# First channel-mixing stage of a fused three-block kernel: float32 products in place of split ones, and the weight preparation re-slotted

**Profiler page.** How to read it: one execution, slowest core, us unless ns; L and a number is a source line. 1 busy time by engine, 2 the same in 40 slices (tenths; PEclk the granted TensorE clock), 3 DMA queues, 4 the chain that set the end, 5 groups by cost and what they waited for, 6 DMA issues and landing times.

```text
span 518.2 us, 8001 instructions
## 1 busy us (share of the span) xinstructions
PE 479.4 (93%) x2774; PEld 446.4 (86%) x2774; DVE 277.4 (54%) x584; ACT 242.2 (47%) x523; POOL 52.4 (10%) x97
## 2 busy tenths in 40 slices
PE   5876998999999999898999999899899999999996
PEld 5764677877999999797899999787799998899996
DVE  4148476989325433889625333798625333862221
ACT  2169557877323433786333424676533333541221
POOL 4001000232000000132000000042000000330000
PEclk9999699999999999999999999999999999999999
DMA  7732200100100100200200000000000000000000
GB/s 243 280 107 61 101 1 15 58 1 9 52 2 0 32 1 15 68 1 0 60 0 0 30 0 15 27 1 1 0 1 1 16 16 0 14 2 0 16 15 14
DMA packets 12284, 16.57 MB, mean 32 GB/s; under 512 B 1184, under 2 KB 10272, under 8 KB 12256
## 3 DMA queue, kind: packets, MB, share of 16 engines
q1 hardware_dynamic: 10656, 10.89, 6.6%
q0 software_dynamic: 1456, 5.30, 3.0%
q10 hardware_dynamic: 144, 0.00, 0.0%
HBM read 13.96 MB, written 2.23 MB: 31 GB/s over the span
## 4 chain that ended last, share of the span: by engine, by line
PE 74%; DVE 16%; issue 5%; ACT 3%; DMA 1%; POOL 1%; DVEq 0%; SPq 0%; ACTq 0%; POOLq 0%
PE bank L1075 20%; PE bank L1077 18%; PE bank L1076 18%; PE bank L1109 4%; PE bank L1145 3%; PE bank L1178 2%; DVE vn_lo L949 2%; PE bank L1132 2%; DVE bn L931 2%; PE bank L1233 2%; PE bank L1095 2%; PE bank L1234 2%; DVE k L897 2%; DVE k_lo L908 1%; DVE val L942 1%
## 5 line engine op out<-in xcount | busy, mean ns | idle before, releaser
L1075 PE MATMUL bank<-ws_hi,vn_hi 128*128 128x384 f32 (+1 forms) x384 | 128.3, 334 | 7.5 <-DVE vn_lo L949 5.8
L1077 PE MATMUL bank<-ws_hi,vn_lo 128*128 128x384 f32 (+1 forms) x384 | 126.2, 329 | 0.0
L1076 PE MATMUL bank<-ws_lo,vn_hi 128*128 128x384 f32 (+1 forms) x384 | 126.1, 328 | 0.0
L1075 PEld LDWEIGHTS bank<-ws_hi,vn_hi 128*128 128x128 f32 x384 | 72.1, 188 | 13.7 <-DVE vn_lo L949 10.9
L1076 PEld LDWEIGHTS bank<-ws_lo,vn_hi 128*128 128x128 f32 x384 | 72.2, 188 | 0.4
L1077 PEld LDWEIGHTS bank<-ws_hi,vn_lo 128*128 128x128 f32 x384 | 72.1, 188 | 0.0
L614 ACT ACTIVATE k<-bank 128x384 f32<-128x384 f32 (+1 forms) x96 | 45.0, 469 | 51.1 <-PE bank L1077 49.5
L650 ACT ACTIVATE u<-bank 128x384 f32<-128x384 f32 (+1 forms) x48 | 22.7, 474 | 74.5 <-PE bank L1077 74.3
L509 POOL TENSOR_TENSOR rstd<-mv,scalars 128x1 f32<-128x1 f32 x36 | 17.2, 478 | 365.3 <-DVE mv L935 365.3
L965 DVE TENSOR_TENSOR gt_lo<-gt,gt_hi 128x384 fp32r<-128x384 f32 (+1 forms) x48 | 25.6, 534 | 50.8 <-ACT gt_hi L525 50.7
L525 ACT ACTIVATE gt_hi<-gt 128x384 fp32r<-128x384 f32 (+1 forms) x48 | 24.3, 506 | 57.3 <-PE bank L1077 41.0
(11 more groups left out here) (122 smaller groups left out, 914.8 us busy)
## 6 DMA issues: line engine op xcount, KB each, us to landing
raw_ws<-wsT POOLq DMA_DIRECT2D x8, 544.0 KB, 5.0
kraw<-kT SPq DMA_DIRECT2D x4, 544.0 KB, 3.8
vraw<-vx SPq DMA_DIRECT2D x4, 528.0 KB, 4.3
qraw<-qT SPq DMA_DIRECT2D x8, 192.0 KB, 2.9
outT<-ob SPq DMA_DIRECT2D x8, 192.0 KB, 1.9
qraw<-qT SPq DMA_DIRECT2D x4, 160.0 KB, 2.2
outT<-ob SPq DMA_DIRECT2D x4, 160.0 KB, 2.2
raw_ws<-wsT POOLq DMA_DIRECT2D x2, 272.0 KB, 4.0
```

The lines of the kernel that those rows point to most:

```text
L1075: mm(dst, w[0], x[0], start=start, stop=False)
L1076: mm(dst, w[0], x[1], start=False, stop=False)
L1077: return mm(dst, w[1], x[0], start=False, stop=stop)
```

**Old kernel.**

| | before |
|---|---|
| median of 3 runs | 517.39 us (517.08 to 520.38) |
| profiled execution, its own time | 520.0 us |
| its span | 518.2 us |
| PE busy | 479.4 us (93%) |
| PE weight load (PEld) busy | 446.4 us (86%) |
| DVE busy | 277.4 us (54%) |
| ACT busy | 242.2 us (47%) |
| POOL busy | 52.4 us (10%) |

**Computes.**

```python
def _attn_ref(q, k, v, S1, S2):                      # 4 batches, 4 heads, 1088 tokens, 32 wide
    phi = lambda x: outer(S1 x, S2 x)                # 64 features of a token
    kv = np.einsum('bhsf,bhsd->bhfd', phi(k), v); z = np.sum(phi(k), axis=2)
    return (phi(q) kv) / (phi(q) z + 1e-06)

def _moe_ref(x, mu_k, mu_r, w_k, w_v, w_r):          # d_model 128, d_ff 1024
    x_prev = x one token earlier
    xk = mu_k * x + (1.0 - mu_k) * x_prev
    xr = mu_r * x + (1.0 - mu_r) * x_prev
    k = np.maximum(xk @ w_k, 0.0)
    v = k * k @ w_v
    r = 1.0 / (1.0 + np.exp(-(xr @ w_r)))
    return (r * v)

def _moe2_ref(x, w_in, w_spatial, b_spatial, w_out):
    h = np.maximum(x @ w_in, 0.0)
    u, v = (h[..., :512], h[..., 512:])
    v_n = (v - mean(v)) / np.sqrt(var(v) + 1e-06)
    v_s = np.einsum('ts,bsd->btd', w_spatial, v_n) + b_spatial[None, :, None]
    return (u * v_s) @ w_out
```

**Patch.** In the stages lead and first the mixed inputs `xk` and `xr` are no longer split: up and receptance multiply the float32 mixture by the float32 weight, one `matmul` call each. So `w_k` and `w_r` are split only for the later stages. The raw spatial weights are loaded into the place of their rests (`ws_lo`), so all loads are issued at once when the first values are in, with no wait for earlier preparation. The 15 preparations get new slots: 2, 3, 5, 6, 7, 10, 11, 13, 14, 15 and 17 to 21, in a new order, where `wk` and `wr` were in the stage lead and the other 13 in slots 1 to 9, 11, 13, 15 and 17.

```diff
-PREPARED = ["wk", "wr", "ws0", "ws1", "ws2", "ws3", "ws4", "win", "wout", "wv", "ws5", "ws6", "ws7", "half", "bias"]
-PREP_AT = {n + 1 if n < 8 else 2 * n - 7: name for n, name in enumerate(PREPARED[2:])}
+PREPARED = ["win", "wout", "ws0", "ws1", "ws2", "ws3", "ws4", "ws5", "ws6", "ws7", "half", "bias", "wv", "wk", "wr"]
+PREP_AT = dict(zip((2, 3, 5, 6, 7, 10, 11, 13, 14, 15, 17, 18, 19, 20, 21), PREPARED))
...
-    ws_lo = [put(f"ws_lo{s}", [P, S], F32R) for s in range(FULL)]
+    raw_ws, ws_lo = zip(*[value_and_lo(f"ws{s}", [P, S]) for s in range(FULL)])
...
+    def whole_mix(kind, g):
+
+        return kind in ("lead", "first") and g < NG
+
+    def mixed(kind, g, k):
+
+        return xr_f if k else xk_first[g - 1] if kind == "first" and g in (1, 2) else xk_f
...
         pool.wait_ge(sm["v_in"], 32)
-        for s in range(5):
+        for s in range(FULL):
             load_ws(s)
-        pool.wait_ge(sm["w_lo"], prepared("wk"))
-        load_ws(5)
-        pool.wait_ge(sm["w_lo"], prepared("ws0"))
         for half in range(2):
-            g_.dma_start(raw_ws[FULL][64 * half:64 * half + 64, :], wsT[FULL * P:S, :]).then_inc(sm["w_sp8"], 16)
-        pool.wait_ge(sm["w_lo"], prepared("ws1"))
+            g_.dma_start(raw_half[64 * half:64 * half + 64, :], wsT[FULL * P:S, :]).then_inc(sm["w_sp8"], 16)
...
-        pool.wait_ge(sm["w_lo"], prepared("wout"))
-        load_ws(6)
-        load_ws(7)
...
             def mix_hi(G, n, g, k):
+
+                if whole_mix(kind, g):
+                    return
...
-                prepare_hi("wk")
                 q_turned(0, n, -1, 0)
                 q_turned(0, n, -1, 1)
-                prepare_hi("wr")
                 x_out(0, n, -1)
-                mix_hi(0, n, 0, 0)
...
             def mix_lo(G, n, g, k):
+                if whole_mix(kind, g):
+                    return
...
                 kv_mask()
-                prepare_lo("wk")
-                prepare_lo("wr")
                 divide(0)
                 mix(0, n, 0, 0)
-                mix_lo(0, n, 0, 0)
...
             def up(g, j):
                 n = tok(g)[1]
                 pb = bank(("up", g, j))
+                cols = slice(P * j, P * j + P)
+                if kind == "first":
+                    pe.wait_ge(sm["mix_b"], 2 * g + 1)
+                    mm(pb[:, 0:n], raw_wk[:, cols], mixed(kind, g, 0)[:, 0:n], start=True, stop=True) \
+                        .then_inc(sm["a_full"], 1)
+                    return
...
             def receptance(g):
...
-                pe.wait_ge(sm["xr_lo"], i * NG + g + 1)
+                if kind == "first":
+                    pe.wait_ge(sm["mix_b"], 2 * g + 2)
+                    mm(pb[:, 0:n], raw_wr[:, :], xr_f[:, 0:n], start=True, stop=True).then_inc(sm["a_full"], 1)
+                    return
...
-                pe.wait_ge(sm["w_lo"], prepared("wr"))
-                pe.wait_ge(sm["w_v"], 16)
+                for weight in ("w_k", "w_r", "w_v"):
+                    pe.wait_ge(sm[weight], 16)
```

More of the change, by code:

```diff
@@ L111, in k2_split @@
     return max(at + 1 - (UPS - DOWN_LAG), 0) if isinstance(i, int) and i == 0 else DOWN_LAG + (i - 1) * UPS + at + 1
-PREPARED = ["wk", "wr", "ws0", "ws1", "ws2", "ws3", "ws4", "win", "wout", "wv", "ws5", "ws6", "ws7", "half", "bias"]
-PREP_AT = {n + 1 if n < 8 else 2 * n - 7: name for n, name in enumerate(PREPARED[2:])}
-assert max(PREP_AT) < UPS - 2
+PREPARED = ["win", "wout", "ws0", "ws1", "ws2", "ws3", "ws4", "ws5", "ws6", "ws7", "half", "bias", "wv", "wk", "wr"]
+PREP_AT = dict(zip((2, 3, 5, 6, 7, 10, 11, 13, 14, 15, 17, 18, 19, 20, 21), PREPARED))
+assert len(PREP_AT) == len(PREPARED) and max(PREP_AT) < UPS - 2
 HEAD = 2
@@ L322, in build @@
     xr_f, xr_lo = value_and_lo("xr", [P, GMAX])
-    xk_first = [(put(f"xk1_{n}_hi", [P, GMAX], F32R, at=u_at + 4 * GMAX * 2 * n),
-                 put(f"xk1_{n}", [P, GMAX], F32, at=u_at + 4 * GMAX * (2 * n + 1)),
-                 put(f"xk1_{n}_lo", [P, GMAX], F32R, at=u_at + 4 * GMAX * (2 * n + 1))) for n in range(2)]
+    xk_first = [put(f"xk1_{n}", [P, GMAX], F32, at=u_at + 4 * GMAX * n) for n in range(2)]
     qraw = put("qraw", [P, GMAX], F32)
@@ L350, in build @@
     raw_win = stage("raw_win", 2, [P, FF])
-    WS_SLOT = [3, 4, 5, 6, 7, 0, 1, 2, 3]
-    raw_ws = [stage(f"raw_ws{s}", WS_SLOT[s], [P, S]) for s in range(NT)]
+    raw_half = stage("raw_half", 3, [P, S])
     raw_bias = stage("raw_bias", 4, [P, S])
@@ L548, in prepare_hi @@
                 act.wait_ge(sm["w_sp8"], 32)
-                made = copy(ws_both[:, :], raw_ws[FULL][:, :])
+                made = copy(ws_both[:, :], raw_half[:, :])
             elif name == "bias":
@@ L605, in mix_hi @@
             def mix_hi(G, n, g, k):
+                if whole_mix(kind, g):
+                    return
                 act.wait_ge(sm["mix_b"], 2 * G + k + 1)
-                hi, x, _ = mixture(kind, g, k)
-                copy(hi[:, 0:n], x[:, 0:n]).then_inc(sm[("xk_hi", "xr_hi")[k]], 1)
+                copy((xk_hi, xr_hi)[k][:, 0:n], mixed(kind, g, k)[:, 0:n]).then_inc(sm[("xk_hi", "xr_hi")[k]], 1)
             def relu(g, j):
@@ L786, in prepare_lo @@
             if name == "half":
-                lo, raw, hi = ws_both[64:128, :], raw_ws[FULL][64:128, :], ws_both[64:128, :]
+                lo, raw, hi = ws_both[64:128, :], raw_half[64:128, :], ws_both[64:128, :]
             elif name == "bias":
@@ L857, in mix @@
             def mix(G, n, g, k):
-                dst = mixture(kind, g, k)[1][:, 0:n]
+                dst = mixed(kind, g, k)[:, 0:n]
                 if k == 0:
@@ L867, in mix_lo @@
             def mix_lo(G, n, g, k):
-                hi, x, lo = mixture(kind, g, k)
-                dve.wait_ge(sm[("xk_hi", "xr_hi")[k]], G + 1)
-                v_.tensor_tensor(lo[:, 0:n], x[:, 0:n], f32(hi[:, 0:n]), ALU.subtract) \
+                if whole_mix(kind, g):
+                    return
+                hi, lo = ((xk_hi, xk_lo), (xr_hi, xr_lo))[k]
+                dve.wait_ge(sm[("xk_hi", "xr_hi")[k]], G + 1 - NG)
+                v_.tensor_tensor(lo[:, 0:n], mixed(kind, g, k)[:, 0:n], f32(hi[:, 0:n]), ALU.subtract) \
                   .then_inc(sm[("xk_lo", "xr_lo")[k]], 1)
@@ L1159, in up @@
                 pb = bank(("up", g, j))
+                cols = slice(P * j, P * j + P)
[4 more added lines that the diff above has]
+                    return
                 if j == 0:
[L1161 to L1164, removed]
+                    pe.wait_ge(sm["xk_lo"], (i - 1) * NG + g + 1)
+                three(pb[:, 0:n], (wk[0][:, cols], wk[1][:, cols]), (xk_hi[:, 0:n], xk_lo[:, 0:n]), True, True) \
                     .then_inc(sm["a_full"], 1)
@@ L1187, in receptance @@
                 pb = bank(("r", g))
-                pe.wait_ge(sm["xr_lo"], i * NG + g + 1)
+                if kind == "first":
+                    pe.wait_ge(sm["mix_b"], 2 * g + 2)
+                    mm(pb[:, 0:n], raw_wr[:, :], xr_f[:, 0:n], start=True, stop=True).then_inc(sm["a_full"], 1)
+                    return
+                pe.wait_ge(sm["xr_lo"], (i - 1) * NG + g + 1)
                 three(pb[:, 0:n], (wr[0][:, :], wr[1][:, :]), (xr_hi[:, 0:n], xr_lo[:, 0:n]), True, True) \
```

**Forecast.** ScalarE and VectorE were taken to set the pace in slots 0 to 11, TensorE after the stage first. The terms -1.1 - 5 + 1.5 gave about -4.6 us: 512.8 us, with 8 chances in 10 for 508 to 518 us.

**Outcome.** New time over old: 0.9955, so close to no change.

| | before | after |
|---|---|---|
| median | 518.81 us (517.08 to 520.7, 20 runs) | 516.6 us (514.34 to 518.85, 20 runs) |
| ratio after to before | | 0.9955, 95% interval 0.9939 to 0.9971 |
| span of the profiled execution | 518.2 us | 514.2 us |

The change makes the kernel 0.45% faster, about 2.2 us. 4.6 us were forecast. Both kernels spread over more than 3 us from one execution to the next, more than the change is worth, so the spread is part of what has to be understood.

What follows compares the result with a forecast made beforehand.

Steps and rivals of the forecast that it cites:

- the first up starts 1.1 us earlier: End of the lead: a copy of 0.53 us and a subtraction of 0.57 us leave the chain, -1.1 us.
- each of the 27 whole products is 0.11 us longer: 24 ups and 3 receptances: 0.64 us whole against 0.53 us split where TensorE sets the pace, 3.0 us in all.
- slots 0 to 11 gain 5 us net: Stage first: less ScalarE work, less TensorE waiting and longer full clock give -6.5 us; longer products cost 1.4 us.
- slots 12 to 23 lose 1.5 us: Stage first: longer products add 1.5 us, partly taken by idle time; eight preparations add 0.5 us of waits; net +1.5 us.
- the other side: Slots 8 to 11 keep waits and slow clock, late preparations hold TensorE up: 519 us; no chance of its own given.
- the earlier loads change nothing: Weight loads issued earlier: no change in time expected, since nothing was seen to wait for them.

**Why the prediction was wrong.**

The main cause of the measured outcome: with TensorE at full clock the change is worth only about 0.7 us, by estimate, where 4.6 us were forecast. The rest of its 2.2 us comes from a fall of TensorE's clock in slots 9 to 11 of the first stage, which the changed kernel shortens and does not remove. The two traces of before have spans of 518.2 and 516.7 us and lose 5.1 and 3.4 us to that fall, so both come to 513.1 to 513.3 us without it. The changed kernel's executions at a mean clock of 1.0 have spans of 512.5 to 512.8 us. Executions with one and the same mean clock of 0.999 differ by about as much: 515.5 and 515.6 us before, 514.4 to 514.9 us changed. In a second comparison, of ten executions of the changed kernel, no gain was clear of the noise (ratio 0.999, 0.9971 to 1.001): six of the ten had a mean clock of 0.992, where three of the first twenty had 0.991.

The fall goes with a wait that the order of the preparations makes. With the first five preparations moved to slots 1 to 5, so that none stands in slots 6 to 9, and nothing else changed, TensorE's wait for the query features fell from 1.5 to 0.3 us and the kernel took 514.31 us (ratio 0.992, 0.9894 to 0.9947), with both halves of the first stage as long as in the changed kernel's trace in which the clock stayed up there. So the shorter wait saved no time of its own. What went is the long executions: the five spans lie at 511.9 to 513.5 us, the changed kernel's twenty at 512.5 to 516.3.

How much of these 2.3 us in the medians is clock is only in part on record. The median of the mean clocks rose from 0.9975 to 1.0, which makes about 1.3 us. The executions at 0.999 stand about 2 us above the changed kernel's best, and in the kernel before as far above the estimate of 513.1 to 513.3 us, though next to no fall is recorded for them. A slow start that ended 1.1 us later, which the record does not show either, was seen between two traces of the changed kernel. No execution at 0.999 was traced, so what costs them the rest stays open.

- Forecast: the first up starts 1.1 us earlier, since the copy and the subtraction of the first mixture leave the chain. Right: slot 0 started at 27.3 to 27.4 us against 28.4 to 28.55 us.
- Forecast: each of the 27 whole products is 0.11 us longer where TensorE sets the pace, 3.0 us in all. The size was right (0.65 against 0.53 us), but it was not paid in slots 12 to 23: with the old slots they took 26.55 us, with split products and with whole ones alike, so idle time of TensorE took all of it. In slots 0 to 11 at the old slots it was made up for too: about 29.2 us with split products (34.3 less 5.1, and 32.7 less 3.4, an estimate) and 29.3 us with whole ones. That the splits which left the other engines paid for it is likely, but not shown by a run of its own.
- Forecast: slots 0 to 11 gain 5 us net, because ScalarE and VectorE have less to do and the clock stays up. This is the step that failed, as a size. ScalarE did lose work as forecast, 4.6 us (25.24 to 20.60) for the 4.5 expected. In the pair of traces first compared the gain of these slots was even 6.9 us. But the forecast took one trace's fall of the clock for a fixed cost of the kernel before and its absence for certain. In a second pair of traces the gain was 2.8 us (32.70 to 29.88), with the clock falling in both kernels. At full clock it is 1.8 us (29.2 to 27.4), and 1.1 + 1.8 less the 2.3 us that slots 12 to 23 lost is again 0.6 us.
- The profile before gave a warning that was not used: the profiled execution took 520.0 us beside a median of 517.39 us. The trace came from one of the longest executions (11 of the 37 of the second comparison have spans of 518.2 us or more), and the fall in it cost 5.1 us, where it cost 3.4 us in the second trace, from an execution near the median.
- Forecast: slots 12 to 23 lose 1.5 us, of them 1.0 by longer products net of idle time and 0.5 by waits behind eight preparations. They lost 2.3 us (26.55 to 28.86), most of it in idle time of TensorE, which stood at 2.96 us, against 1.12 us with whole products at the old slots. The times of slots 12 to 21 run parallel with those of the old slots, to 0.2 us; 2.15 us are lost from slot 22 to the end of the stage. There the rests of two weights, 1.29 and 1.22 us on VectorE, stand on the chain ahead of the next mixture. Spreading the late preparations mended this end (4.3 to 2.1 us) and made a new wait of 1.3 us in slot 18.
- Forecast as the other side: the waits of slots 8 to 11 and their slow clock stay because three preparations in a row stand just before the turn. That is in part what happened: the wait was 1.5 us where it had been 2.4 us, and the clock still fell in one of the changed kernel's two traces. The change's own new slots made it: whole products with the old slots wait 0.9 us there, show no fall in this stage, and took 514.15 us (ratio 0.9928, 0.9899 to 0.9956).
- Forecast: the earlier loads change nothing. No weight's load ends a wait of TensorE in any trace of the changed kernel. They were not tried alone.

So the whole products, with the earlier loads, were worth nearly all of the gain that was there to be had, and the re-slotting took a large part of it back: the ratio is 0.9928 without it, and 0.9955 and 0.999 with it. In the traces with a wait of 0.3 and of 0.9 us the clock did not fall in this stage. With 1.5 us it fell in one of three traces, and with 2.4 and 2.5 us in all three. That it is the wait itself, and not also how full the slots around it are, rests on one move only. In a trace with the late preparations spread and the 1.5 us wait left as it was, the clock did not fall, so the wait does not fix whether the clock falls.

Inside a fall the granted clock of a whole microsecond is 0.50 and never between. The page "TensorE: Matmul & The Clock Gate" of the Trainium skill says in its Part 1 that only half and full rate were found in such records, beside a third rate that needs three or more busy cores on a die, and that the number of slow matmuls at a kernel's start differs from run to run of one kernel. The traces agree: one core runs here and shows the two rates alone, and slot 4 of the changed kernel began 9.4 us after slot 0 in one trace and 10.5 us after it in the other, because the slow start ended later.

**What to carry to other kernels.**

When the clock of TensorE falls in a trace, take the cost of the fall out, compare the versions at full clock, and then ask separately in how many executions the fall comes; look at the clocks of all executions, and at whether the profiled one was near the median, before its fall is booked as gain. The mean clock of an execution is a rough guide only, since it counts falls that cost nothing and misses slow time that is not recorded. Here, taking a wait of 1.5 us away saved nothing in the stretches at full clock and about 2 us in the median, so the place of filler work matters most just ahead of such a wait. Where two engines share a chain of small steps, a filler of 1.2 us goes into a slot without such steps, and runs of fillers in the last slots of a stage are paid by the next one.

**What the runs showed of the hardware.**

The granted clock in the records begins at 1.00, but the matmuls up to slot 1 run at about half rate: the first whole up took 1.62 us at a recorded 1.00, the same product 0.65 us from slot 2 on in the same trace. When this slow start ends differs by execution: slot 2 began 4.9 us after slot 0 in one trace of the changed kernel and 5.5 us in the other, and slot 4 9.4 and 10.5 us after it. A fall in a stage that had none in other traces (369 to 372 us, in one of the two traces of the changed kernel) cost 1.6 us: from the start of the stage full to the last copy of the output it took 427.9 us, and 426.3 us in the other trace of the same kernel. A fall behind the last matmul costs nothing and still lowers the mean clock: with the old slots put back the mean is 0.998, and its only fall begins at 509.8 us, where the last matmul ends at 509.5 us.
